# Three edits to a fused attention and two-mixture kernel: where value means are halved, when half an expert's weights load, and identity products before the first expert tile

## What was changed

The last four of five halvings of the second group of the first batch's value means, and the scaling, go from GpSimd to VectorE; the first halving stays on GpSimd. Of the four quarters of the second expert's weights, the last two are issued by ScalarE behind its first exponential of the mixture, which needs the first gathered tile; SyncE waits for all of the second expert's weights before it issues those of the third and fourth. TensorE does products of the identity with itself, whose result nothing reads: 9 after the ranks, 7 after the table, and one before each of the five reads of tile bounds and one after them. The first bound is the constant 0 and is no longer read. The function `fill` moves up and writes to another bank.

```diff
--- before.py
+++ after.py
@@ -580,6 +580,7 @@
 
             sp.wait_ge(s.list_made, 1)
             sp.wait_ge(s.gathered, 16)
+            sp.wait_ge(s.second_weights, 32 * C)
             load_weights(2)
             load_weights(3)
             ends = [sp.value_load(tile_bounds[0:1, e:e + 1], min_val=0, max_val=SLOTS - 2) for e in range(1, E + 1)]
@@ -697,9 +698,7 @@
             right_edges(0)
             maxima(0)
             pool.wait_ge(s.blocks_in2, 16)
-            for step in range(FOLDS):
-                fold(0, step, slice(1, 2))
-            average(0, slice(1, 2))
+            fold(0, 0, slice(1, 2))
 
             def const(ins):
                 ins.then_inc(s.consts_pool, 1)
@@ -1011,6 +1010,11 @@
             ranks, table = bank[0], bank[2]
             totals = bank[4]
 
+            def fill(n):
+
+                for _ in range(n):
+                    mm(bank[5][:, 0:P], ident[:, :], ident[:, :], start=True, stop=True, skip_group_check=True)
+
             pe.wait_ge(s.phase_ready, 1)
             mm(ranks[:, 0:(NT + 1) * E], before[:, :], chosen_h.rearrange("p j e -> p (j e)"), start=True, stop=False,
                skip_group_check=True)
@@ -1023,17 +1027,23 @@
                     mm(totals[:, 0:E], ones[:, :], chosen_n, start=True, stop=True, skip_group_check=True
                        ).then_inc(s.totals_ps, 1)
             last.then_inc(s.ranked_ps, 1)
+            fill(9)
             for j in range(NT):
                 if j % (NT // 2) == 0:
                     pe.wait_ge(s.phase_ready, 2 + j // (NT // 2))
                 last = mm(table[:, 0:2 * SLOTS], low_hot[:, j // 2, :, j % 2],
                           ids_hot[:, :, j // 2, :, j % 2], start=(j == 0), stop=(j == NT - 1))
             last.then_inc(s.table_ps, 1)
+            fill(7)
 
 
             tb, hb, yb, xb, lb = bank[3], [bank[4], bank[5]], bank[6], bank[7], bank[0]
             pe.wait_ge(s.list_made, 1)
-            bounds = [pe.value_load(tile_bounds[0:1, e:e + 1], min_val=0, max_val=SLOTS - 2) for e in range(0, 6)]
+            bounds = [0]
+            for e in range(1, 6):
+                fill(1)
+                bounds.append(pe.value_load(tile_bounds[0:1, e:e + 1], min_val=0, max_val=SLOTS - 2))
+            fill(1)
 
             def turn1():
                 for c in range(C):
@@ -1214,11 +1224,6 @@
 
             for n in range(STEPS):
                 step(0, n)
-            def fill(n):
-
-                for _ in range(n):
-                    mm(yb2[0][:, 0:P], ident[:, :], ident[:, :], start=True, stop=True, skip_group_check=True)
-
             fill(8)
             step(1, 0)
             turn_first(0)
@@ -1348,7 +1353,7 @@
                         act.wait_ge(s.v_mean_made, B + 1)
                         act.wait_ge(s.k_turned, B * TB)
                     load_quarter((g - QUARTERS_AT) // 2)
-            for n in range(C, 2 * C):
+            for n in range(C, 2 * C - 2):
                 load_quarter(n)
 
 
@@ -1361,6 +1366,8 @@
                              accum_out=g_sum).then_inc(s.exp_made, 1)
 
             gate_exp(0)
+            for n in range(2 * C - 2, 2 * C):
+                load_quarter(n)
             with act.Fori(0, total) as g:
                 for half in range(2):
                     act.wait_ge(s.up_done, 2 * g + half + 1)
@@ -1560,6 +1567,14 @@
                                  op=ALU.add).then_inc(s.first_chain, 1)
                 dve.wait_ge(s.first_chain, step + 1)
             v_.tensor_scalar(v_mean[0][0:HB, 0, :], x0[0:HB, 0, 0:D], 1.0 / BLOCK, None, ALU.mult
+                             ).then_inc(s.v_mean_made, 1)
+            dve.wait_ge(s.v_chain, 1)
+            for step in range(1, 5):
+                half = BLOCK * D >> step + 1
+                v_.tensor_tensor(out=x0[0:HB, 1, 0:half], in0=x0[0:HB, 1, 0:half], in1=x0[0:HB, 1, half:2 * half],
+                                 op=ALU.add).then_inc(s.first_chain, 1)
+                dve.wait_ge(s.first_chain, 5 + step)
+            v_.tensor_scalar(v_mean[0][0:HB, 1, :], x0[0:HB, 1, 0:D], 1.0 / BLOCK, None, ALU.mult
                              ).then_inc(s.v_mean_made, 1)
             dve.wait_ge(s.masks_made, 13)
             mask_scores(0)
```

## What the kernel has to compute

```python
def _attn_ref(q, k, v):                       # q, k, v: (4, 8, 768, 64)
    block, window = (32, 16)
    nb = S // block
    scale = 1.0 / np.sqrt(D)
    k_sum = k.reshape(B, H, nb, block, D).max(axis=3)
    v_sum = v.reshape(B, H, nb, block, D).mean(axis=3)
    scores_l = scale * np.matmul(q, k.transpose(0, 1, 3, 2))
    mask_l = np.abs(pos[:, None] - pos[None, :]) < window
    scores_s = scale * np.einsum('bhsd,bhnd->bhsn', q, k_sum) + np.log(block)
    scores_all = np.concatenate([np.where(mask_l, scores_l, -1e9), scores_s], axis=-1)
    a = softmax(scores_all)
    return np.matmul(a, np.concatenate([v, v_sum], axis=2))

def _moe_ref(x, w_skip, w_gate, w1, w2):      # x: (3072, 512), 8 experts, 512 -> 1024 -> 512
    out = x.copy()
    do_compute = x @ w_skip > 0
    xc = x[do_compute]
    logits = xc @ w_gate
    e_idx = np.argmax(logits, axis=1)
    gate_w = softmax(logits)[np.arange(len(xc)), e_idx]
    for e in range(E):
        mask = e_idx == e
        y[mask] = gate_w[mask, None] * (np.maximum(xc[mask] @ w1[e], 0.0) @ w2[e])
    out[do_compute] = xc + y
    return out

def _moe2_ref(x, w_gate, w1, w2):
    # pairs (token, expert) in falling order of x @ w_gate; a token goes to the first
    # expert that still has room, each expert takes N // E = 384 tokens
    for e in range(E):
        out[mask] = np.maximum(x[mask] @ w1[e], 0.0) @ w2[e]
    return out

# reference: x = attention output as (3072, 512); x = _moe_ref(x); return _moe2_ref(x)
```

## Baseline

| what | value |
|---|---|
| time, median of 3 runs | 804.5 us (802.59 to 804.95) |
| the profiled execution: its own time | 807.26 us |
| the profiled execution: its span | 805.2 us |
| TensorE busy with products | 734.8 us, 91% of the span |
| VectorE / ScalarE / GpSimd busy | 359.6 / 218.1 / 189.1 us |
| chain that ended last, by engine | PE 83%, DVE 7%, DMA 3%, issue 2%, SyncE's queue 2% |
| mean granted TensorE clock | 0.94 of full speed |

### One profiled run, no edit

The page is one execution under the profiler, slowest core; times in us unless marked ns, Lnnn a source line. Parts: engine busy times, 40 slices in busy tenths (PEclk is TensorE's granted clock), DMA queues, the critical chain, the costliest instruction groups (busy, mean ns, idle before and its releaser), DMA issues.

```text
span 805.2 us, 13948 instructions
## 1 busy us (share of the span) xinstructions
PE 734.8 (91%) x4586; PEld 513.8 (64%) x4586; DVE 359.6 (45%) x1477; ACT 218.1 (27%) x685; POOL 189.1 (23%) x253
## 2 busy tenths in 40 slices
PE   4789999998499999998259999999999999999995
PEld 3789999998487787675255455565555555455552
DVE  3458787977411111122774637356273654600000
ACT  3557887884011111111001021111111111021210
POOL 7455656632111111111010200202020020211001
PEclk8789999998599999999559999999999999999998
DMA  9888988576871628700051704206061240752000
GB/s 223 193 176 208 243 215 188 149 224 225 330 301 37 228 81 313 293 8 8 2 182 69 263 27 172 106 20 266 13 242 46 97 180 14 263 208 80 26 1 39
DMA packets 130483, 119.89 MB, mean 149 GB/s; under 512 B 95874, under 2 KB 95874, under 8 KB 130240
## 3 DMA queue, kind: packets, MB, share of 16 engines
q1 hardware_dynamic: 115312, 87.71, 35.5%
q10 hardware_dynamic: 9360, 15.47, 6.2%
q0 software_dynamic: 5760, 16.03, 5.7%
HBM read 105.95 MB, written 16.50 MB: 152 GB/s over the span
## 4 chain that ended last, share of the span: by engine, by line
PE 83%; DVE 7%; DMA 3%; issue 2%; SPq 2%; POOL 1%; ACTq 1%; ACT 0%; POOLq 0%; DVEq 0%
PE bank L1189 21%; PE bank L1204 21%; PE bank L1070 9%; PE bank L1087 9%; PE bank L944 4%; PE bank L923 4%; PE bank L1122 3%; PE bank L933 2%; PE bank L966 2%; PE bank L1151 1%; DMA weights<-in_v 1%; DVE scratch L1427 1%; PE bank L956 1%; PE bank L1050 1%; PE bank L910 1%
## 5 line engine op out<-in xcount | busy, mean ns | idle before, releaser
L1189 PE MATMUL bank<-scratch,weights 128*128 128x384 f32 x512 | 177.0, 498 | 0.2 <-issue 0.2
L1204 PE MATMUL bank<-weights,scratch 128*128 128x512 f32 x384 | 175.2, 600 | 0.0
L1189 PEld LDWEIGHTS bank<-scratch,weights 128*128 128x128 f32 x512 | 94.2, 192 | 63.1 <-issue 9.5
L1204 PEld LDWEIGHTS bank<-weights,scratch 128*128 128x128 f32 x384 | 69.6, 190 | 70.7 <-issue 68.4
L1285 ACT ACTIVATE scratch<-shared,neg_max 128x120 f32<-128x120 f32 x192 | 73.4, 385 | 33.6 <-DVE neg_max L1438 27.0
L1389 ACT ACTIVATE scratch<-bank 128x384 f32<-128x384 f32 x64 | 31.4, 491 | 152.8 <-PE bank L1189 152.8
L693 POOL TENSOR_TENSOR scratch<-scratch,row_inv 128x480 f32<-128x480 f32 x48 | 47.3, 986 | 76.6 <-DVE row_inv L1448 76.2
L1070 PEld LDWEIGHTS bank<-mix,weights 128*128 128x128 f32 x512 | 61.7, 199 | 5.2 <-issue 5.2
L1070 PE MATMUL bank<-mix,weights 128*128 128x128 f32 x512 | 62.6, 282 | 1.4 <-DVE mix L1667 1.4
L860 POOL DMA_INDIRECT out<-scratch,idx x24 | 24.3, 1015 | 148.7 <-ACT scratch L1395 146.9
L1087 PE MATMUL bank<-weights,mix 128*128 128x512 f32 x128 | 58.2, 597 | 0.0
(11 more groups left out here) (247 smaller groups left out, 951.3 us busy)
## 6 DMA issues: line engine op xcount, KB each, us to landing
weights<-in_moe_w SPq DMA_DIRECT2D x20, 2048.0 KB, 7.7
scratch<-in_moe_w SPq DMA_DIRECT2D x8, 2048.0 KB, 16.0
weights<-in_moe_w ACTq DMA_DIRECT2D x16, 512.0 KB, 5.8
mix<-in_v SPq DMA_DIRECT2D x40, 192.0 KB
rows<-row SPq DMA_DIRECT2D x24, 264.5 KB, 3.6
scratch<-in_q SPq DMA_DIRECT2D x24, 256.0 KB, 4.7
weights<-in_k SPq DMA_DIRECT2D x21, 256.0 KB, 5.1
weights<-in_v ACTq DMA_DIRECT2D x24, 192.0 KB, 4.3
```

What stands on the lines that cost most here:

```text
L1189: last = mm(hb2[f % 2][:, 0:CAP], w1_sb[odd][:, c, f * P:(f + 1) * P], xT2[odd][:, c, :], start=(c == 0), stop=(c == C - 1), skip_group_ch ...
L1204: last = mm(yb2[c % 2][:, :], hT2[odd][:, f, c * P:(c + 1) * P], w2_sb[odd][:, f, :], start=(f == 0), stop=(f == FC - 1), skip_group_check ...
```

## Timing with the edit

Run time stayed within half a per cent, down by 0.34%.

| kernel | time, median | lowest to highest | runs |
|---|---|---|---|
| before | 803.77 us | 800.64 to 807.6 | 20 |
| changed | 801.62 us | 797.77 to 804.63 | 20 |

The ratio is 0.9966, with a 95% interval of 0.9952 to 0.998: the changed kernel is faster by 0.34%, or 2.7 us (1.6 to 3.9). Ratios here are those of the comparison, and differ a little from the quotient of the medians. One execution of either kernel differs from the next by several us, so single times say little, and most of what follows is read from stretches of the traces.

What follows compares the result with a forecast made beforehand. The prediction put the gain at two places on the chain of waits where TensorE waits or runs slowly, the start and the first gather: 1.2 + 0.8 + 1.8 - 0.2 = 3.6 us off, about 800.9 us, range 798.0 to 803.4.

Steps and rivals of the forecast that it cites:

- The means leave about 1.4 us sooner and 1.2 of it is kept: At the start, where the first product with values waits for the means: 1.2 us off, DMA engines being nearly full.
- Half of the second expert's weights behind the gather takes 0.8 us off it: At the first gather, landing in 4.08 us: holding back 2 MB removes the transfer backlog, 0.8 us off.
- The identity products raise the clock before the first tile, but gaps remain: 1.8 us, less 0.2 for reads and products that end after the gather has landed: First tile's upward products, first half 6.57 us at clock 0.50: 1.8 us off, less 0.2 for late reads and products.
- That gaps lose the clock: Between ranks and table and after the turning, idle gaps remain, so 1.8 us is taken for the clock.
- 0.5 us on turning the gathered tile: At the first gathered tile's turning: a high clock saves 0.5 us, beside at most 3.0 us on the upward products.
- The strongest way to the other side: Low clock, slow products and interleaved reads delay the turning 1 us or more, full DMA swallows earlier means: 805.3 us.

Runs made afterwards that it cites:

- the filled gap: Changed kernel plus four identity products around the three bound reads after the first gathered tile's turning; 798.45 us (ratio 0.9917), again 799.57 us (0.9953).

## Review

### Why the prediction was right, and what of it was not

In the traces of the two kernels the gain lies on the chain of waits up to the first tile, and most of it is TensorE running at a clock of 1.00 instead of 0.50. The second half of that tile's upward products starts 3.00 us sooner: 1.61 come from the clock (1.24 of it in the tile's first half, 6.57 us before and 5.33 now), 1.09 from attention that ends sooner, 0.30 from a shorter gather. Timed, the difference is 2.7 us (1.6 to 3.9). Which of the three edits brings which part is shown only in part, as said below. The forecast was 3.6 us, and 800.9 us with a range to 803.4; measured were 801.6. That 800.9 came so near is in part luck: the 3.6 us were 0.9 too many, but they were taken off 804.5, the median of three runs, where 20 runs gave 803.8.

- *The means leave about 1.4 us sooner and 1.2 of it is kept.* VectorE's four halvings took 1.72 us, as estimated from its five (1.7), and the stores of the means were issued 1.6 us sooner. Attention ended 1.09 us sooner in this pair of traces. With the halvings moved alone the tile of queries that TensorE waits for landed 0.94 us sooner, but the time did not move measurably (ratio 0.9997, 0.9974 to 1.0019). A gain near 1 us is less than the times of such a run can show, and attention's last gates started anywhere from 189.3 to 193.8 us among kernels with the same halvings, by the clock. Among the three with the halvings not moved they started at 193.0, 193.7 and 194.3. So the earlier landing is shown, and that 1.1 us of it reach the end of attention is not: the kernel before was profiled at the late end.
- *Half of the second expert's weights behind the gather takes 0.8 us off it.* In the changed kernel's trace it was 0.3 us. Over all profiles the gather took 3.7 us with them held back (eight profiles) and 4.6 with them ahead (four), so the size was right on average, and the kernel before happened to be profiled at the short end. Moving them alone did not change the time measurably (1.0007, 0.9984 to 1.0029).
- *The identity products raise the clock before the first tile, but gaps remain: 1.8 us, less 0.2 for reads and products that end after the gather has landed.* The trace gives 1.61 us: 1.24 in the first half of the tile, 0.28 up to the gather and 0.09 after it; the turning was not held up, so the 0.2 were nothing. The size was right, but that the products earn it is not shown. They did raise the clock, at 202.8 us, so that the table and the turning ran at 1.00; it fell again at 213.0, after the idle stretch behind the turning, and the tile began at 0.50. With the identity products alone its first half took 6.74 us, as long as before, and the time was unchanged within its interval (0.999, 0.9973 to 1.0007). With the held weights alone, and no identity product, it took 5.32 us, as in the changed kernel. The same split holds in all six profiles whose gap behind the turning is left as it was: 6.28 to 6.74 us with all weights ahead of the gather (three), 5.22 to 5.33 with half of them held back (three). The clock rose 5.2 to 6.1 us after the tile's start in the former and 2.9 to 3.1 in the latter. So in these traces the 1.24 us go with the held weights, an effect of theirs on the clock that I had not forecast; why it is so stays open.
- *That gaps lose the clock* is shown. With four more products in just the stretch behind the turning the clock held and the first half took 3.83 us. So it did in all six profiles of kernels with three or four products there, with a product beside every read of a bound, and with the weights held back (3.82 to 3.83 us). The stretch from the gather to the tile's second half was 1.5 and 1.4 us shorter for it in two pairs of traces that differ by the four products alone, and the kernel took 798.5 and 799.6 us in two timings, where the changed kernel took 801.6 and 802.5.
- *0.5 us on turning the gathered tile.* I had included this as part of the most that the clock can give. The turning did go from 1.11 to 0.66 us, and almost nothing of it arrived: behind it stand three reads of tile bounds at 0.66 us each, which I had not priced.
- *The strongest way to the other side: slow products and interleaved reads delay the turning.* They did not. The turning started 0.05 us after the gather's landing; a product hides in the read beside it. Reading all eight bounds ahead did delay it, by 0.6 us.
- *What I left out.* That the clock's state differs from one execution to the next, at three places (near 46, 200 and 410 us), by 0.7 to 2.7 us each in the pairs of traces seen. The times of 20 runs of one kernel spread over 7 us, and 1.9 us of the 4.9 by which the two profiled executions differ come after the first mixture, which the change does not speed up. Whoever reads 4.9 us from the two pages overrates the change.

How much each of the three edits is worth in time by itself stays open: the three alone give ratios of 0.9997, 1.0007 and 0.999, each with about 0.2% of uncertainty, and all together 0.9966. On top of the filled gap the held weights were worth 2.0 us of that stretch in the traces, 1.2 of it in the gather and 0.5 in the first half of the tile; timed, 2.6 us of median, or 1.4 us by ratios whose intervals overlap. There the weights and the identity products do help each other in the traces; that they do so in the changed kernel is not shown.

### What to carry to other kernels

Idle products before a stretch of dense work paid here only where they reached up to it: look at every gap between the last of them and the work, and put single products beside the slow scalar instructions there, where they cost next to nothing. Four products in the right gap took 1.4 to 1.5 us off the stretch in the traces (1.7 and 4.0 us in two timings, by the ratios), where the 22 products of the change, alone, gained nothing that the times or that stretch show. When several edits touch one stretch, look at the traces of each alone before crediting one: here the gain of the first tile came with the weights held back, and not with the products meant for it. In a kernel whose clock changes by chance, compare stretches of the traces from event to event, not spans, and treat the difference between two profiled executions as one draw. Before filling waits elsewhere, check which engine's chain sets the pace: 43 products in a phase paced by VectorE won nothing.

### What the runs showed of the hardware

- A read of a tile bound into TensorE's registers took 0.66 to 0.70 us, with or without an identity product (0.27 us at the high clock) beside it.
- The granted clock fell though TensorE was idle for no more than 1.78 us at a time: after three microseconds with 0.33, 0.52 and 0.00 us busy. With 0.42, 0.93 and 0.68 busy in their place it held.
- In one stretch TensorE was busy for 17.72 of 20 us, with 8-column products and identity products, and the clock stayed at 0.50 throughout.
- The kernel with the four products in the gap had the clock low from 196.4 to 203.2 us in one execution, and from 202.6 to 206.0 in another. The Trainium skill, TensorE: Matmul & The Clock Gate, section "Part 1: The HAM clock gate", says that the watch on activity runs free and doesn't reset when a kernel starts. The two traces agree with this, though they don't prove it.
- A gather of 128 rows of 2.1 KB on otherwise idle transfer engines took 3.7 us from the start of its issue, of which GpSimd's own instruction is 1.25.
